# A two-layer kernel behind a chunked attention: one run per row for the inputs, first loads reordered over two queues, items behind the scores, second softmax normalised by VectorE

### Which function is being tuned?

```python
a = softmax(phi) over the 576 rows of a head, for each of its 32 memories
k_m, v_m = a^T k, a^T v                               # 32 x 64 for each head
attn = softmax(q k_m^T / 8)                           # 576 x 32 for each head
x = attn v_m, heads side by side                      # 4608 x 512
h = x @ w_in;  x = where(h > 0, h, exp(min(h,0)) - 1) @ w_out        # first layer
h = x @ w2_in; out = (h * clip(h + 3, 0, 6) / 6) @ w2_out            # second layer
```

### What was edited?

- **Layout.** k, v and phi of a head lie in one run per partition (`t.k`, `t.v`, `t.rows` with the head as outer index). Phi and k loads then have 192 and 384 floats in a row; v has 65 floats per row, the last being the one for the sums, so its load still has pieces of 64. The multiplications of `S_KV` read two runs of 65 floats (`keys_values`), 130 columns; the 65th of the first run is whatever follows k, its result is not read.
- **Ones** are written once per set and no more before each group; `ones` per group leaves GpSimd's list.
- **First loads.** SP: phi of A, k of A, k of B, q of A, q of B, and then the weights. ACT: phi of B, v of A, then an exponential of one column (which loads the function table), v of B. Group 2's loads on SP become phi, k and v, q, behind `load_out(1)`.
- **Items in the prologue.** Both items come behind both groups' scores on TensorE, the second into the banks `ATT` after VectorE has read group 0's scores. ScalarE copies both behind `S_EXP`; VectorE's low part of item 0 stands behind `S_NORM`, that of item 1 at the end of `S_PT`. `up1(0, 0)` no longer waits for item 1; `up1(0, 1)` does, before item 2.
- **Softmax of group 1** in the prologue is multiplied by the inverse sums on VectorE, and in `S_PT` both transposes come first, then both low parts.
- `S_SCORES` also waits for `vT_made`.

```diff
-    KVW = 2 * DH + 1
-    KV_BYTES = -(-MAC * CH * KVW * 4 // 32) * 32
+    VW = DH + 1
+    K_WORDS = MAC * CH * DH + 8
+    KV_BYTES = -(-(K_WORDS + MAC * CH * VW) * 4 // 32) * 32
...
-            t.rows = place("rows" + tag, [CH, P], F32, at_rows)
+            t.rows = place("rows" + tag, [MAC, CH, M], F32, at_rows)
-            t.kv = place("kv" + tag, [CH, MAC, KVW], F32, at_kv)
+            t.kv = place("kv" + tag, [3 * K_WORDS], F32, at_kv)
+            t.k = t.kv[:, 0:MAC * CH * DH].rearrange("p (h j d) -> p h j d", h=MAC, j=CH)
+            t.k_end = t.kv[:, MAC * CH * DH:K_WORDS]
+            t.v = t.kv[:, K_WORDS:K_WORDS + MAC * CH * VW].rearrange("p (h j d) -> p h j d", h=MAC, j=CH)
...
+        def keys_values(t, h, j):
+            i = h * CH + j
+            apart = K_WORDS + i
+            return t.kv[0:ROWS, i * DH:i * DH + 2 * apart].rearrange("p (k c) -> p k c", k=2)[:, :, 0:VW]
...
# TensorE
-                            mm = nc.tensor.matmul(ps[lm, t.bank, 0:KVW], t.rows[0:ROWS, j, lm], t.kv[0:ROWS, j, h],
+                            mm = nc.tensor.matmul(ps[lm, t.bank, 0:2 * VW], t.rows[0:ROWS, h, j], keys_values(t, h, j),
...
                 elif stage == S_SCORES:
                     pe.wait_ge(kmT_copied, g + 1)
+                    pe.wait_ge(vT_made, g + 1)
...
-                elif f == 1 and beyond(u):
-                    pe.wait_ge(w1_lo_made, 2 * (2 * u + 3))
+                elif f == 1:
+                    pe.wait_ge(w1_lo_made, 2 * item_index(u, 0, items_in(u, 0)[f]))
...
-                if f == 0 and not beyond(u):
-                    pe.wait_ge(w1_lo_made, 2 * PRE)
...
             for stage in STAGES:
+                attention(0, stage, A)
+                attention(1, stage, B_)
                 if stage == S_SCORES:
                     item_inputs(0, 0, 2)
                     item(0, HID)
-                elif stage == S_PT:
                     item_inputs(1, 1, 2)
-                    pe.wait_ge(w1_lo_made, 2)
-                    item(1, HID)
-                attention(0, stage, A)
-                attention(1, stage, B_)
+                    pe.wait_ge(p_sub_step, 1)
+                    item(1, ATT)
...
# ScalarE
             for h in range(MAC):
-                act.dma_start(B_.kv[0:ROWS, :, h, 0:DH], k_d[:, 2 * h + 1]).then_inc(B_.kv_loaded, 16)
-                act.dma_start(B_.kv[0:ROWS, :, h, DH:2 * DH], v_d[:, 2 * h + 1]).then_inc(B_.kv_loaded, 16)
+                act.dma_start(A.v[0:ROWS, h, :, 0:DH], v_d[:, 2 * h]).then_inc(A.kv_loaded, 16)
+            act.wait_ge(zeros_ready, 1)
+            nc.scalar.activation(g1[0][:, 0:1], one_half[:, 0:1], ACT.Exp)
             for h in range(MAC):
-                for e in range(2):
-                    rows = slice((h % 2 * 2 + e) * SQ, (h % 2 * 2 + e + 1) * SQ)
-                    act.dma_start(B_.q[h // 2][rows], q_d[e, :, 2 * h + 1]).then_inc(B_.q_loaded[h // 2], 16)
+                act.dma_start(B_.v[0:ROWS, h, :, 0:DH], v_d[:, 2 * h + 1]).then_inc(B_.kv_loaded, 16)
...
# VectorE, S_NORM
+                    if t is B_:
+                        dve.wait_ge(p_norm_step, 3 * g + 3)
+                        nc.vector.tensor_tensor(t.p[:], t.p[:], inverse_sums(t), ALU.mult).then_inc(p_ready_b, 1)
...
# VectorE, prologue
+                if stage == S_PT:
+                    turn_back(0, A, 0)
+                    turn_back(1, B_, 1)
+                    low_part(0, 0)
+                    low_part(1, 1)
+                    item(1, 1, ATT)
+                    continue
...
-                if stage in (S_Q1, S_NORM):
-                    item(int(stage == S_NORM), int(stage == S_NORM), HID)
+                if stage == S_NORM:
+                    item(0, 0, HID)
...
# SyncE
             load_phi(0, 0, A)
-            load_kv(0, 0, A)
+            for t, gi in ((A, 0), (B_, 1)):
+                for h in range(MAC):
+                    load(t.k[0:ROWS, h], k_d, head_of(gi, gi, h), t.kv_loaded)
+            load_q(0, 0, A)
+            load_q(1, 1, B_)
             load_in(0, 0, w1_in_loaded[0])
-            load_q(0, 0, A)
             load_in(1, 0, w1_in_loaded[1])
             load_out(0, 0)
             load_in(2, 0, w1_in_loaded[2])
             load_in(3, 0, w1_in_loaded[3])
-            loads_behind(0, 2, 0)
-            for i in range(1, 4):
+            load_out(1, 0)
+            sp.wait_ge(pT_made, 1)
+            load_phi(2, 0, A)
+            sp.wait_ge(scores_done, 1)
+            load_kv(2, 0, A)
+            sp.wait_ge(qT_made, nth(0, 1))
+            load_q(2, 0, A)
+            for i in range(2, 4):
                 load_out(i, 0)
             loads_behind(2, 3, 1)
```

More of the change, by code:

```diff
@@ L202, in build @@
             t.ps_scores = ps[:, t.bank:t.bank + 2, 0:HALF]
-            t.ps_kv = ps[:, t.bank, 0:2 * DH].rearrange("p (k c) -> p k c", k=2)
-            t.ps_a_sum = ps[:, t.bank, 2 * DH:KVW]
+            t.ps_kv = ps[:, t.bank, 0:2 * VW].rearrange("p (k c) -> p k c", k=2)[:, :, 0:DH]
+            t.ps_a_sum = ps[:, t.bank, 2 * VW - 1:2 * VW]
             t.ps_max = ps[:, t.bank, 0:ROWS]
@@ L571, in _ @@
                 attention(1, stage, B_, 1)
-                if stage in (S_Q1, S_EXP):
-                    item(int(stage == S_EXP), int(stage == S_EXP), HID)
+                if stage == S_EXP:
+                    item(0, 0, HID)
+                    item(1, 1, ATT)
             half(0, 0, True)
@@ L591, in attention @@
                     dve.wait_ge(t.phi_loaded, 16 * MAC * nth_load(g))
-                    nc.vector.tensor_reduce(t.row_max, t.rows[0:ROWS].rearrange("p j c -> p c j"), AX.X, ALU.max)\
+                    nc.vector.tensor_reduce(t.row_max.rearrange("p (h m) -> p h m", m=M),
+                                            t.rows[0:ROWS].rearrange("p h j m -> p h m j"), AX.X, ALU.max)\
                         .then_inc(row_max_made, 1)
@@ L634, in attention, with turn_back, low_part @@
                     nc.vector.reciprocal(t.p_inv, t.p_sum_eps).then_inc(p_norm_step, 1)
+                    if t is B_:
+                        dve.wait_ge(p_norm_step, 3 * g + 3)
+                        nc.vector.tensor_tensor(t.p[:], t.p[:], inverse_sums(t), ALU.mult).then_inc(p_ready_b, 1)
                 elif stage == S_PT:
-                    dve.wait_ge(p_ready, g + 1)
-                    nc.vector.transpose(pT_raw[slot][:], t.p_flat).then_inc(pT_made, 1)
-                    dve.wait_ge(pT_hi_made, g + 1)
-                    nc.vector.tensor_tensor(pT_lo[slot][:], pT_raw[slot][:], pT_hi[slot][:].bitcast(F32),
-                                            ALU.subtract).then_inc(pT_lo_made, 1)
+                    turn_back(g, t, slot)
+                    low_part(g, slot)
+            def turn_back(g, t, slot):
+                if t is B_:
+                    dve.wait_ge(p_ready_b, 1)
+                else:
+                    dve.wait_ge(p_ready, g if beyond(g) else 1)
+                nc.vector.transpose(pT_raw[slot][:], t.p_flat).then_inc(pT_made, 1)
+            def low_part(g, slot):
+                dve.wait_ge(pT_hi_made, g + 1)
+                nc.vector.tensor_tensor(pT_lo[slot][:], pT_raw[slot][:], pT_hi[slot][:].bitcast(F32),
+                                        ALU.subtract).then_inc(pT_lo_made, 1)
             def item(i, n, bank):
@@ L743, in normalise, with ones @@
                 pool.wait_ge(p_norm_step, 3 * g + 3)
-                nc.gpsimd.tensor_tensor(
-                    t.p[:], t.p[:], t.p_inv.rearrange("p (k o) -> p k o", o=1).to_broadcast([P, TB, M]),
-                    ALU.mult).then_inc(p_ready, 1)
-            def ones(g, t):
-                nc.gpsimd.memset(t.kv[0:ROWS, :, :, 2 * DH:KVW], 1.0).then_inc(ones_made, 1)
+                nc.gpsimd.tensor_tensor(t.p[:], t.p[:], inverse_sums(t), ALU.mult).then_inc(p_ready, 1)
+            def ones(t):
+                nc.gpsimd.memset(t.k_end[:], 0.0)
+                nc.gpsimd.memset(t.v[0:ROWS, :, :, DH:VW], 1.0).then_inc(ones_made, 1)
             def split_x2(n, buf):
@@ L765, in half @@
                                 normalise(u + AHEAD, A)
-                                if not isinstance(u, int) or u + AHEAD + 1 < GROUPS:
-                                    ones(u + AHEAD + 1, A)
                     if first:
@@ L780, in _ @@
                                     pattern=[[-1, P]], channel_multiplier=1).then_inc(ident_ready, 1)
-            ones(0, A)
-            ones(1, B_)
+            ones(A)
+            ones(B_)
             nc.gpsimd.memset(one_half[:], 0.5).then_inc(zeros_ready, 1)
@@ L786, in _ @@
             normalise(0, A)
-            normalise(1, B_)
-            ones(2, A)
             half(0, 0, True)
@@ L811, in load_phi @@
                 for h in range(MAC):
-                    load(t.rows[0:ROWS, :, h * M:(h + 1) * M], phi_d, head_of(g, gi, h), t.phi_loaded)
+                    load(t.rows[0:ROWS, h], phi_d, head_of(g, gi, h), t.phi_loaded)
             def load_kv(g, gi, t):
```

(4 more changed lines are left out.)

13 lines of the change are left out of this document (7 added, 6 removed).

### Where does the old version spend its time?

How to read it: one execution, slowest core, us unless ns; L and a number is a source line. 1 busy time by engine, 2 the same in 40 slices (tenths; PEclk the granted TensorE clock), 3 DMA queues, 4 the chain that set the end, 5 groups by cost and what they waited for, 6 DMA issues and landing times.

```text
span 1556.6 us, 24307 instructions
## 1 busy us (share of the span) xinstructions
PE 1505.0 (97%) x9552; PEld 1309.5 (84%) x9552; DVE 666.6 (43%) x1195; ACT 635.3 (41%) x1331; POOL 128.2 (8%) x99
## 2 busy tenths in 40 slices
PE   3699999999999999999999999999999999999999
PEld 2598989989898899989988888888888888888887
DVE  2666556555655556554532232323222232323222
ACT  1566555555555556555732222222222222222222
POOL 0230000000000000001821010101010010101000
PEclk9899999999999999999999999999999999999999
DMA  9533222223323222313220101010000101010000
GB/s 242 134 69 70 54 64 63 51 49 70 69 54 66 63 48 49 70 35 133 82 69 0 55 0 55 1 54 0 22 31 0 54 0 54 0 54 0 27 0 27
DMA packets 215976, 79.37 MB, mean 51 GB/s; under 512 B 190288, under 2 KB 198480, under 8 KB 215888
## 3 DMA queue, kind: packets, MB, share of 16 engines
q1 hardware_dynamic: 204048, 76.08, 19.4%
q10 hardware_dynamic: 11840, 2.07, 1.0%
HBM read 59.24 MB, written 18.87 MB: 50 GB/s over the span
## 4 chain that ended last, share of the span: by engine, by line
PE 86%; DVE 4%; ACT 4%; issue 2%; ACTq 2%; DMA 1%; SPq 1%; POOL 0%; DVEq 0%
PE ps L259 28%; PE ps L261 27%; PE ps L260 27%; PE ps L286 2%; DMA rows<-in_phi 1%; DVE g L654 1%; PE ps L301 1%; PE ps L312 1%; ACT g L503 1%; SPq L804 1%; ACT g L501 1%; DVE w_lo L646 1%; ACTq L566 1%; DVE g_lo L661 1%; ACT w_hi L483 0%
## 5 line engine op out<-in xcount | busy, mean ns | idle before, releaser
L259 PE MATMUL ps<-g_hi,w_out_lo 128*128 128x288 f32 x1024 | 313.0, 306 | 4.1 <-ACT y_sb L525 3.0
L261 PE MATMUL ps<-g_hi,w_out_hi 128*128 128x288 f32 x1024 | 301.6, 295 | 0.0
L260 PE MATMUL ps<-g_lo,w_out_hi 128*128 128x288 f32 x1024 | 301.5, 294 | 0.0
L667 DVE SCALAR_TENSOR_TENSOR g<-g,ps 128x512 f32<-128x512 f32 x144 | 99.2, 689 | 450.7 <-ACT g L515 450.7
L515 ACT ACTIVATE g<-ps,one_half 128x512 f32<-128x512 f32 x144 | 99.3, 690 | 465.7 <-PE ps L261 465.7
L259 PEld LDWEIGHTS ps<-g_hi,w_out_lo 128*128 128x128 f32 x1024 | 192.1, 188 | 42.1 <-issue 22.5
L259 PE MATMUL ps<-x_hi,w_in_lo 128*128 128x512 f32 x576 | 224.1, 389 | 0.0
L261 PE MATMUL ps<-x_hi,w_in_hi 128*128 128x512 f32 x576 | 224.1, 389 | 0.0
L260 PE MATMUL ps<-x_lo,w_in_hi 128*128 128x512 f32 x576 | 224.1, 389 | 0.0
L259 PE MATMUL ps<-w_out_hi,g_lo 128*128 128x512 f32 x576 | 224.1, 389 | 0.0
L260 PE MATMUL ps<-w_out_lo,g_hi 128*128 128x512 f32 x576 | 224.1, 389 | 0.0
(11 more groups left out here) (102 smaller groups left out, 1810.2 us busy)
## 6 DMA issues: line engine op xcount, KB each, us to landing
layer_out<-y_sb SPq DMA_DIRECT2D x16, 576.0 KB, 3.2
x_raw<-layer_out SPq DMA_DIRECT2D x9, 1024.0 KB, 6.8
kv<-in_k SPq DMA_DIRECT2D x60, 144.0 KB, 3.4
kv<-in_v SPq DMA_DIRECT2D x60, 144.0 KB, 3.5
q<-in_q SPq DMA_DIRECT2D x120, 72.0 KB, 2.3
w_in_raw<-in_moe_w_in SPq DMA_DIRECT2D x8, 1024.0 KB, 10.9
w_out_raw<-in_moe_w_out SPq DMA_DIRECT2D x8, 1024.0 KB, 6.5
out<-out_sb SPq DMA_DIRECT2D x8, 1024.0 KB, 5.1
```

Of the source, the lines that this page charges most:

```text
L259: nc.tensor.matmul(dst, a_lo, b_hi, start=first, stop=False)
L260: nc.tensor.matmul(dst, a_hi, b_lo, start=False, stop=False)
L261: return nc.tensor.matmul(dst, a_hi, b_hi, start=False, stop=last)
L667: nc.vector.scalar_tensor_tensor(g, g, 1.0, hid(f, BLOCK), ALU.min, ALU.mult).then_inc(turn_over, 1)
```

### What were the times without the change?

| | |
|---|---|
| median of 3 runs | 1558.96 us |
| the profiled execution's own time | 1558.29 us |
| its span | 1556.6 us |
| TensorE busy | 1505.0 us (97%) |
| VectorE busy | 666.6 us (43%) |
| ScalarE busy | 635.3 us (41%) |
| GpSimd busy | 128.2 us (8%) |
| granted TensorE clock, mean | 0.995 |

### What did the forecast say?

TensorE was taken to bound nearly all the time, leaving gains mainly in the first 51.5 us. The profiled 1558.3 - 15.4 (earlier first up1) + 0.2 (wider S_KV) gave 1543.1 us, range 1540 to 1549.

### What happened to the run time?

Run time went down by 1.0%.

The changed kernel takes 1541.67 us (median of 4 runs, 1541.21 to 1542.62) beside 1557.87 us for the kernel before on the same chip: ratio 0.9895, 95% interval 0.988 to 0.991. The profiled executions are 1541.21 us for 1558.29, spans 1539.4 for 1556.6: 17.2 us less. The forecast was 1543.1 with a range from 1540 to 1549.

What follows compares the result with a forecast made beforehand.

Steps and rivals of the forecast that it cites:

- What can be won, and where: Whole kernel: removing no matrix work wins in the first 51.5 us, a little in the next 26.5, next to nothing behind.
- from there to the end the same 1505 us: From the first up1 multiplication to the end: 1505 us as before (1556.6 - 51.5), within 2.
- Step 1: Kernel start: phi lands at 5.5 us, the exponential starts at 11.1, S_KV of group 0 ends at 13.7.
- Step 2: Prologue: v of group 1 lands at 15.2 plus 0.3 us, between 13.2 and 17.5; its S_KV ends at 18.3.
- middle: Landing of group 1's v: 15.2 us, between 12.9 with nothing beside it and 17.2 with both queues served in turn.
- Step 3: Prologue, from group 1's S_KV: third q transpose ends 3.3 us later, at 21.6; VectorE's transpose comes at 23.8.
- q not binding: Prologue: the 12 q loads needed are in at 18.7 us, two transposes end at 20.2, before the 21.6 needed.
- Step 4: VectorE's transpose to first up1: 12.95 us, plus 0.76 for the multiplication, minus 1.4 for the transposes, gives 12.3; start at 36.1.
- Covers: Work expected hidden: items by some 3 us, item 1's low part, and group 2's phi by 0.8 us.
- Phi of group 2 "at 38.5": First half: group 2's phi lands at 38.5 us, VectorE wants it at 39.3; a microsecond late costs at most one.
- The queue's rival: Prologue: queues share engines, group 1's v lands with the last q at 20.6 us, total 1548.5; chance 0.12.
- The half that gives back: The 26.5 us behind the start: group 2's phi or a weight comes 3 us late, total 1546; chance 0.12.
- S_KV in two runs: Every group: S_KV slows reading two runs of 65 floats; at half the pace 26.8 us more, total 1569.9; chance 0.03.

Runs made afterwards that it cites:

- e1: The changed kernel with phi alone back in the old layout (tile, loads and views): 1549.06 us, ratio 0.9941.
- e2: The kernel before with phi alone in the new layout: 1552.92 us, ratio 0.9972.
- e5: The changed kernel with SyncE waiting for group 1's v before it issues the first q: 1545.95 us, ratio 0.9911.
- e8: The changed kernel with S_PT's old order in the prologue (transpose and low part of group 0, then group 1's): 1543.43 us, ratio 0.9896.
- e7: The changed kernel with group 1's multiplication by the inverse sums back on GpSimd: 1543.30 us, ratio 0.9899.
- e9: The changed kernel with group 2's phi loaded ahead of w_out's second piece on SyncE: 1541.15 us, ratio 0.9882.
- e10: e9 with group 1's multiplication by the inverse sums on GpSimd as well: 1540.59 us, ratio 0.9886.
- e4: The changed kernel with both layouts (phi's, and k's and v's) old, only the orders new: 1550.01 us, ratio 0.9954.

### Why was the prediction right, and where it was not?

- **What can be won, and where: half right.** The first 51.5 us gave 12.0. "Next to nothing behind" was wrong: 5.2 us came from there. The profile of before held it. The source view of phi's reduction says that VectorE waited for phi eight times, 12.2 us, of which 6.6 in the prologue, and TensorE's waits had `y_sb` with 3.0 us in six. I had neither among my rows, priced phi's layout only for the start, and looked for its effect on VectorE in the stride of the reduction. The term "from there to the end the same 1505 us" is the step that failed; e1 and e2 show that phi's layout makes it 1500.
- **The signs that the prediction named.** Three of them came out against it: the first up1 was to start between 35 and 38 us (39.53), the stretch behind to stay within 2 us of 1505 (1499.9), and VectorE not to wait for `rows` in the first half (0.78 us). The others held: S_KV of group 1 started at 18.46 for a bound of 19, and the exponential at 11.58.
- **Step 1, phi and the exponential.** VectorE began at 5.12 us (5.5 forecast); the exponential started at 11.58, behind ScalarE's last issue, and not at 10.3. S_KV of group 0 then waited for v, in at 12.95 and not at 10 to 11, to 13.09.
- **Step 2, v of group 1: mis-sized beyond its bounds.** It was forecast to land at 15.5, at most at 17.5, and landed at 18.33. Two things were off. The 1.77 MB of phi and k were priced at the weights' 385 GB/s; from 2.4 to 10 us, with v beside them, all moved at 237 to 243 GB/s. And q's packets moved beside v's from about 11 us on (its first load had landed at 13.69), as the upper bound had it from 8.6 us on; that was worth 2.2 us (e5). The "middle" of 12.9 and 17.2 is also 15.05 and not the 15.2 taken, a slip of 0.15 us. S_KV of group 1 ended at 21.3 instead of 18.3.
- **Step 3.** From there to the third transpose's end it was 3.6 us for 3.3, 0.16 of it a wait for q. q itself was all in at 25.06 and not 20.6. From 18 to 22 us it had the engines to itself, on one queue, and its packets kept them 73% busy at 122 GB/s, for 182 GB/s in the earlier trace rows, where two queues moved q. SyncE's issues set that pace at least in part: its eight q loads of group 1, 72 KB each, are issued from 18.07 us on in 5.20 us, which is 113 GB/s. No run tested this alone. So "q not binding" was true only just.
- **Step 4, 12.3 us: 12.29.** Its two terms came out one by one: 1.4 forecast for the transposes, 1.5 measured (e8), 0.76 for the multiplication, 0.85 measured (e7).
- **Covers.** Items: hidden, though w_in's second piece landed at 31.51 for 26.0. Phi of group 2 "at 38.5" landed at 43.5, 5 us late, because the six weight loads started behind a q that was 4.5 us late; taking its wait of 0.78 us away won under 0.1 (e9, e10), since GpSimd's work stood in the same place. In e7 0.96 us more of that wait made S_MAX 0.9 us later: so much for being late, as forecast.
- **Rivals.** The queue's rival (v with the last q) described the mechanism rightly and overstated it. The half that gives back did so in e4 and e7, not in the change. S_KV in two runs: 273 ns for each multiplication as before, nothing lost.

So the start is 3.4 us longer than forecast and the stretch behind 5.4 us shorter, which leaves 1.9 us (with rounding) between forecast and profiled execution. The number was right in part by luck: two errors cancel.

### What carries over to other kernels?

In this kernel a load's shape mattered twice: by how long it occupied the DMA engines, and by when it landed behind the wait that lets it go. A transfer that sits between a freed buffer and the next use of it is on a chain even when every engine but one looks idle; look for an engine's short waits on a DMA that come once a period, and follow them to the bound engine through whoever is queued behind them. And before pricing the start of a kernel, add up the packets of all queues: here v on one queue landed 2.2 us earlier once q on the other was held back (e5). Last, before removing a wait, look at what stands behind it: phi's 0.78 us were hidden by GpSimd's work, and taking them away won nothing.

### What did the runs show of the hardware beyond that?

- Four phi loads of 96 pieces of 768 bytes are issued in 1.83 us, and one lands 1.9 us after the start of its issue (median of 52 from 60 to 750 us). Four of 576 pieces of 128 bytes, with the same 72 KB, take 2.82 us, and one lands after 2.5.
- A DMA issue that stands behind an exponential and its ACT_TABLE_LOAD in ScalarE's list did not wait for either: the issue started 0.07 us behind the load's start, and 1.2 us before the exponential. So an engine's list is not always worked strictly in order. The exponentials of 96x768, for their part, started only behind the last issue ahead of them (11.58 behind 11.53 in the change).
- VectorE's subtraction of 128x288 begun beside GpSimd's of 128x512 took up to 1.31 us for 0.45, and ended 0.3 us behind GpSimd's (e9).
- A wait of S_MAX of 1.9 to 2.6 us was followed by a fall of TensorE's granted clock in some kernels and not in others; 1.5 us of a 1540 us kernel hang on it.
